# Fused mixing kernel, tail: a channel product in 16 matmuls per unit, and splitting work moved to GpSimd

## The diff under test

Each unit's channel product has 16 matmuls in place of 19. The outer tiles keep three matmuls each for their own block, and two each for the block from `ends`. For the middle tile, new weight tiles `ch_x` hold the high weights in one half of the output columns and the low weights in the other half, so one matmul with u_h gives both products; the product of the high weights with u_l takes a matmul with `ch_y`, half of whose columns are zero, and `ends` takes one matmul. These sums lie in banks 5 and 6, one for each batch, and their halves have to be added: ScalarE copies half of each bank across partitions into `crossed` (two copies of 64 x 384), VectorE adds twice (64 x 384) into bank 5, and then does its max and add for the middle tile. The outer tiles' max and add comes first on VectorE. u_l is computed by GpSimd from the third unit on, and `ends` is filled by four DMAs of the SyncE queue per unit. The transposed-product sums of both pairs gather in bank 7; the two matmuls with `spread` are gone, and copies by ScalarE with an add by VectorE take their place. In the excerpt, `NB` is 4 and the preparation of `ch_h`, `ch_l`, `ch_x` and `ch_y` earlier in the program has five ScalarE copies, three VectorE subtractions and two memsets in place of one copy and one subtraction.

```diff
-BLOCKS = [(0, 0), (1, 0), (0, 1), (1, 1), (2, 1), (1, 2), (2, 2)]
+BLOCKS = [(0, 0), (1, 0), (1, 2), (2, 2)]
+NB = len(BLOCKS)
+CH_PARTS = 5
...
+        ch_x = sb(early, "ch_x", [P, NB, P], F32R)
+        ch_y = sb(early, "ch_y", [P, 2, P], F32R)
...
-                    sp.wait_ge(tail_lo, 1)
+                    sp.wait_ge(tail_lo, CH_PARTS)
...
+            def load_ends(t):
+                hi, lo = u_h[:, t % 2, 1].bitcast(F32), u_l[:, t % 2, 1].bitcast(F32)
+                to = ends[:].bitcast(F32)
+                sp.wait_ge(uh_ready, t + 1)
+                sp.wait_ge(mix_ready, 2 if t == 2 else 2 * t)
+                sp.dma_start(to[0:64, 0], hi[0:64]).then_inc(ends_loaded[0], 16)
+                sp.dma_start(to[64:P, 1], hi[64:P]).then_inc(ends_loaded[1], 16)
+                sp.wait_ge(ul_ready, t + 1)
+                sp.dma_start(to[64:P, 0], lo[0:64]).then_inc(ends_loaded[0], 16)
+                sp.dma_start(to[0:64, 1], lo[64:P]).then_inc(ends_loaded[1], 16)
+
+            for t in range(2, TU):
+                load_ends(t)
+                if t == 2:
+                    sp.wait_ge(mix_ready, 4)
+                if t < 6:
+                    b = (0, 2, 1, 3)[t - 2]
+                    sp.dma_start(w1_raw[:, b], w1[:, b]).then_inc(w1_loaded[b], 16)
...
+            def split_u(t):
+                g, p = TAIL[t]
+                if 4 <= t < 8:
+                    pool.wait_ge(late_zero, t - 3)
+                pool.wait_ge(uh_ready, t + 1)
+                nc.gpsimd.tensor_tensor(u_l[:, t % 2], Y[:, TP * p:TP * (p + 1), g * GW:(g + 1) * GW],
+                                        u_h[:, t % 2].bitcast(F32), ALU.subtract).then_inc(ul_ready, 1)
+
+            zeros = (w1_l[64:P, 2], w1_l[0:64, 3], w2_y[:, 0, :, 64:P], w2_y[:, 1, :, 0:64])
+            for t in range(2):
                 load_ends(t)
             pool.wait_ge(acc_free, done)
-            for n, zero in enumerate((w1_l[64:P, 2], w1_l[0:64, 3], w2_y[:, 0, :, 64:P], w2_y[:, 1, :, 0:64])):
-                if n:
-                    pool.wait_ge(late_zero, n)
-                nc.gpsimd.memset(zero.bitcast(F32), 0.0).then_inc(late_zero, 1)
-            for t in range(3, TU):
-                load_ends(t)
+            for t in range(2, TU):
+                split_u(t)
+                if 3 <= t < 7:
+                    pool.wait_ge(ul_ready, t + 1)
+                    nc.gpsimd.memset(zeros[t - 3].bitcast(F32), 0.0).then_inc(late_zero, 1)
...
+            def cross(t):
+                act.wait_ge(mix_ready, 2 * t + 1)
+                if t:
+                    act.wait_ge(shared_sum, 2 * t)
+                for b, rows, other in ((5, slice(0, 64), slice(64, P)), (6, slice(64, P), slice(0, 64))):
+                    nc.scalar.activation(crossed[rows], bank[b][other, 0:GW], ACT.Copy).then_inc(cross_ready, 1)
...
+                for half in range(2):
+                    nc.scalar.activation(g_parts[p][:, half], bank[7][half * RANK:(half + 1) * RANK, 0:GW],
+                                         ACT.Copy).then_inc(g_copied, 1)
 
             def split_g(p):
                 act.wait_ge(g_summed, p + 1)
                 act.wait_ge(hid_free, 4)
-                nc.scalar.activation(g_s[:, p * GW:(p + 1) * GW], bank[G_BANK[p]][0:3 * RANK, 0:GW],
-                                     ACT.Copy).then_inc(gs_h, 1)
+                for rows in (slice(0, RANK), slice(2 * RANK, 3 * RANK)):
+                    nc.scalar.activation(g_s[rows, p * GW:(p + 1) * GW], g_parts[p][:, 0], ACT.Copy).then_inc(gs_h, 1)
...
                 if t == 14:
                     v_hi(0, 0)
-                    act.wait_ge(late_lo, 3)
-                    copy_g(0)
-                if t == 15:
+                if t == 16:
                     split_g(0)
                 if t == 20:
                     act.wait_ge(hid_free, 4)
                     u2_half_hi(0, 0, 0, slice(0, FW))
                 if t == 21:
                     u2_half_hi(0, 0, 1, slice(0, FW))
+                if t + 2 < TU:
+                    copy_u(t + 2)
                 if t >= 1:
                     copy_vt(t - 1)
-                if 3 <= t + 1 < TU:
-                    copy_ends(t + 1)
-                if t + 2 < TU:
-                    copy_u(t + 2)
-                if t == 0:
-                    copy_ends(2)
                 if 0 <= t - 4 < 9:
...
+            def sum_g(p):
+                dve.wait_ge(g_copied, 2 * (p + 1))
+                vec.tensor_tensor(g_parts[p][:, 0], g_parts[p][:, 0], g_parts[p][:, 1], ALU.add).then_inc(g_summed, 1)
+
             def g_lo(p):
-                dve.wait_ge(gs_h, p + 1)
-                lo = g_s[RANK:2 * RANK, p * GW:(p + 1) * GW]
-                vec.tensor_tensor(lo, bank[G_BANK[p]][RANK:2 * RANK, 0:GW], lo.bitcast(F32),
+                dve.wait_ge(gs_h, 2 * p + 1)
+                cols = slice(p * GW, (p + 1) * GW)
+                vec.tensor_tensor(g_s[RANK:2 * RANK, cols], g_parts[p][:, 0], g_s[0:RANK, cols].bitcast(F32),
                                   ALU.subtract).then_inc(gs_l, 1)
...
                 if t == 15:
                     v_lo(0, 0)
+                    sum_g(0)
                 if t == 16:
...
-                    for k, (tiles, sums) in enumerate(((slice(TP * p + 1, TP * p + 2), psum[:, 5:6, 0:GW]),
-                                                       (slice(TP * p, TP * p + TP, 2), psum[:, 3:5, 0:GW]))):
-                        dve.wait_ge(mix_ready, 2 * t + k + 1)
-                        y = Y[:, tiles, g * GW:(g + 1) * GW]
-                        vec.scalar_tensor_tensor(y, sums, 0.0, y, ALU.max, ALU.add).then_inc(mix_added, 1)
+                    dve.wait_ge(mix_ready, 2 * (t + 1))
+                    y = Y[:, TP * p:TP * p + TP:2, g * GW:(g + 1) * GW]
+                    vec.scalar_tensor_tensor(y, psum[:, 3:5, 0:GW], 0.0, y, ALU.max, ALU.add).then_inc(mix_added, 1)
+                    for e, rows in enumerate((slice(0, 64), slice(64, P))):
+                        dve.wait_ge(cross_ready, 2 * (t + 1))
+                        vec.tensor_tensor(bank[5][rows, 0:GW], bank[5 + e][rows, 0:GW], crossed[rows],
+                                          ALU.add).then_inc(shared_sum, 1)
+                    dve.wait_ge(shared_sum, 2 * (t + 1))
+                    y = Y[:, TP * p + 1, g * GW:(g + 1) * GW]
+                    vec.scalar_tensor_tensor(y, bank[5][:, 0:GW], 0.0, y, ALU.max, ALU.add).then_inc(mix_added, 1)
                 if t >= 1:
                     split_vt(t - 1)
-                if t + 2 < TU:
-                    split_u(t + 2)
...
+                if t == OF_PAIR:
+                    pe.wait_ge(g_copied, 2)
                 for r in range(KC):
                     pe.wait_ge(vt_lo, KC * t + r + 1)
-                    o = bank[6 + p][0:2 * RANK, 0:GW]
+                    o = bank[7][0:2 * RANK, 0:GW]
...
-            def spread_g(p):
-                pe.wait_ge(g_copied, p + 1)
-                mm(bank[G_BANK[p]][0:3 * RANK, 0:GW], spread[:], g_parts[p][:], start=True, stop=True).then_inc(g_summed, 1)
-
-            pe.wait_ge(tail_lo, 2)
+            pe.wait_ge(tail_lo, CH_PARTS + 1)
             for t in range(TU):
                 pe.wait_ge(ul_ready, t + 1)
                 uh, ul = u_h[:, t % 2], u_l[:, t % 2]
-                if t == 0:
-                    pe.wait_ge(acc_free, EVACS[NS - 2])
-                else:
+                pe.wait_ge(acc_free, EVACS[NS - 2])
+                if t:
                     pe.wait_ge(mix_added, 2 * t - 1)
-                for a, n in ((0, 2), (1, 3), (2, 4)):
-                    dst = bank[5][:, 0:GW]
-                    mm(dst, ch_h[:, n], uh[:, a], start=(a == 0), stop=False)
-                    mm(dst, ch_h[:, n], ul[:, a], start=False, stop=False)
-                    last = mm(dst, ch_l[:, n], uh[:, a], start=False, stop=(a == 2))
-                last.then_inc(mix_ready, 1)
-                if t:
-                    pe.wait_ge(mix_added, 2 * t)
-                for a, n in ((0, 0), (2, 6)):
+                for a, n in ((0, 0), (2, 3)):
                     dst = bank[3 + a // 2][:, 0:GW]
                     mm(dst, ch_h[:, n], uh[:, a], start=True, stop=False)
                     mm(dst, ch_h[:, n], ul[:, a], start=False, stop=False)
                     mm(dst, ch_l[:, n], uh[:, a], start=False, stop=False)
-                for e, n in ((0, 1), (1, 5)):
+                if t:
+                    pe.wait_ge(mix_added, 2 * t)
+                for e in range(2):
+                    if e and t > 16 and t < 20:
+                        pe.wait_ge(bank_out, t - 16)
+                    dst = bank[5 + e][:, 0:GW]
+                    mm(dst, ch_x[:, 3 * e], uh[:, 2 * e], start=True, stop=False)
+                    mm(dst, ch_y[:, e], ul[:, 2 * e], start=False, stop=False)
+                for e in range(2):
+                    if t < 2:
+                        pe.wait_ge(ends_hi, 2 * t + e + 1)
```

(93 more changed lines are left out.)

11 lines of the change are left out of this document (2 added, 9 removed).

## The program it belongs to

```python
x = causal_conv7(x, softmax(weight))                  # layer 1
theta = x @ w_theta                                   # layer 2, 192 x 192
y = w_tok_r @ (x * cos(theta)) + w_tok_i @ (x * sin(theta))   # 4224 x 4224 each
u = x + y
x = u + maximum(u @ w_ch, 0)                          # w_ch is 192 x 192
h = (x.T @ U @ V).T                                   # layer 3, rank 32
u = x + h
out = u + maximum(u @ w_ch1, 0) @ w_ch2               # 192 -> 768 -> 192
```

## Where the time went without the edit

| what | value |
|---|---|
| time, median of 3 runs | 2700.07 us (2699.1 to 2700.07) |
| profiled execution, span | 2698.0 us |
| PE busy | 2691.9 us (100%), 14117 matmuls |
| PE weight loads busy | 2494.4 us (92%) |
| DVE (VectorE) busy | 2160.8 us (80%), 2481 instructions |
| ACT (ScalarE) busy | 1082.1 us (40%) |
| POOL (GpSimd) busy | 218.4 us (8%) |
| granted TensorE clock | 9 tenths or more in all 40 slices |
| chain that ended last | PE 99%, DVE 1% |

### Its profile

One profiled execution on the slowest core, in us unless ns is written; L12 is line 12 of the kernel. 1 busy time (PEld: TensorE's weight loads), 2 busy tenths in 40 slices (PEclk: granted clock), 3 DMA queues, 4 the chain that ended last, 5 costly groups with the idle time before them and its releaser, 6 DMA issues.

```text
span 2698.0 us, 35271 instructions
## 1 busy us (share of the span) xinstructions
PE 2691.9 (100%) x14117; PEld 2494.4 (92%) x14117; DVE 2160.8 (80%) x2481; ACT 1082.1 (40%) x1493; POOL 218.4 (8%) x272
## 2 busy tenths in 40 slices
PE   9999999999999999999999999999999999999999
PEld 7999999999999999999999999999999998888888
DVE  7988988899799799888888997997766885665655
ACT  6544433433433333343333334334232663343333
POOL 0111001001011011010010010110110210000000
PEclk9999999999999999999999999999999999999999
DMA  6879678678687687696696686776873210000000
GB/s 219 205 186 229 166 209 197 167 206 195 175 206 188 179 204 178 183 221 162 190 209 166 200 200 175 204 176 176 208 184 109 59 36 25 25 36 34 29 36 32
DMA packets 106642, 417.12 MB, mean 155 GB/s; under 512 B 11408, under 2 KB 33648, under 8 KB 106480
## 3 DMA queue, kind: packets, MB, share of 16 engines
q0 software_dynamic: 35200, 155.73, 32.3%
q1 hardware_dynamic: 71280, 259.14, 27.2%
HBM read 371.57 MB, written 38.93 MB: 152 GB/s over the span
## 4 chain that ended last, share of the span: by engine, by line
PE 99%; DVE 1%; ACT 0%; issue 0%; DMA 0%; DVEq 0%
PE bank L1431 24%; PE bank L1436 24%; PE bank L1432 24%; PE bank L1545 2%; PE bank L1549 2%; PE bank L1547 2%; PE bank L1546 2%; PE bank L1548 2%; PE bank L1568 2%; PE bank L1567 2%; PE bank L1569 2%; PE bank L1574 2%; PE bank L1573 2%; PE bank L1466 1%; PE bank L1376 1%; PE bank L1372 1%
## 5 line engine op out<-in xcount | busy, mean ns | idle before, releaser
L1431 PE MATMUL bank<-w_h,z_op 128*128 128x448 f32 (+1 forms) x3465 | 1227.8, 354 | 0.7 <-ACT z_op L720 0.6
L1432 PE MATMUL bank<-w_l,z_op 128*128 128x448 f32 (+1 forms) x3465 | 1226.4, 354 | 0.0
L1436 PE MATMUL bank<-w_h,z_op 128*128 128x448 f32 (+1 forms) x3465 | 1199.6, 354 | 0.0
L666 ACT ACTIVATE w_h<-w_raw 128x1344 fp32r<-128x1344 f32 (+1 forms) x385 | 486.0, 1262 | 1011.4 <-PE bank L1436 864.7
L1431 PEld LDWEIGHTS bank<-w_h,z_op 128*128 128x128 f32 x3465 | 651.0, 188 | 42.1 <-issue 1.2
L1436 PEld LDWEIGHTS bank<-w_h,z_op 128*128 128x128 f32 x3465 | 650.7, 188 | 41.6
L1432 PEld LDWEIGHTS bank<-w_l,z_op 128*128 128x128 f32 x3465 | 651.0, 188 | 40.7
L1067 DVE TENSOR_TENSOR w_l<-w_raw,w_h 128x1344 fp32r<-128x1344 f32 (+1 forms) x385 | 567.0, 1473 | 62.3 <-ACT w_h L666 61.8
L627 POOL DMA_DIRECT2D w_raw<-in_w_tok x220 | 193.3, 903 | 1843.3 <-DVE w_l L1067 1107.3
L1294 DVE SCALAR_TENSOR_TENSOR hid_l<-bank,hid_h 128x472 fp32r<-128x472 f32 (+1 forms) x216 | 139.8, 647 | 185.5 <-ACT hid_h L920 183.4
L920 ACT ACTIVATE hid_h<-bank 128x472 fp32r<-128x472 f32 (+1 forms) x216 | 121.7, 563 | 278.3 <-PE bank L1549 277.9
(11 more groups left out here) (168 smaller groups left out, 2916.4 us busy)
## 6 DMA issues: line engine op xcount, KB each, us to landing
w_raw<-in_w_tok SPq DMA_DIRECT2D x220, 672.0 KB, 4.7
w_raw<-in_w_tok POOLq DMA_DIRECT2D x220, 672.0 KB, 6.7
z_raw<-z_out SPq DMA_DIRECT2D x85, 576.0 KB, 6.7
z_out<-zf SPq DMA_DIRECT2D x65, 384.0 KB, 5.9
x_win<-in_xin SPq DMA_DIRECT2D x21, 585.0 KB, 7.2
out<-res SPq DMA_DIRECT2D x16, 708.0 KB, 3.1
ends<-u_l POOLq DMA_DIRECT2D x44, 96.0 KB, 2.2
v_raw<-in_v SPq DMA_DIRECT2D x9, 177.0 KB, 3.7
```

Source lines behind the costliest of these rows:

```text
L666: nc.scalar.activation(w_h[:, s % WRING, :, 0:n], w_raw[:, SLOT[s], :, 0:n], ACT.Copy).then_inc(wh_ready, 1)
L1431: mm(to, zh, w_h[:, slot, k, 0:n], start=(k == 0 and not goes_on), stop=False, skip_group_check=goes_on)
L1432: mm(to, zh, w_l[:, slot, k, 0:n], start=False, stop=False, skip_group_check=goes_on)
L1436: return mm(to, zl, w_h[:, slot, k, 0:n], start=False, stop=(k == KC - 1), skip_group_check=goes_on)
```

## A guess before measuring

The prediction took TensorE to set the pace where the change acts. Of 13.0 us removed, some 10 us come back through waits and extra work, giving 2697 us from the kernel before, range 2687 to 2708 us.

## Timing with the edit

Change in run time: +0.37%.

| kernel | median | runs | ratio to the kernel before, 95% interval |
|---|---|---|---|
| before | 2700.07 us | 2699.10 to 2700.24 | |
| after | 2710.36 us | 2707.95 to 2710.58 | 1.0037, [1.0026, 1.0048] |

What follows compares the result with a forecast made beforehand.

Steps and rivals of the forecast that it cites:

- The gross gain: Tail: three matmuls fewer in each of 22 units remove 11.4 us, the two spread products 1.6 us, 13.0 us in all.
- ordinary units should keep TensorE busy: Ordinary tail units: TensorE needs 4.79 us, VectorE about 4.1 us with waits, leaving about 0.7 us.
- strongest way to the other side: Transfers of ends or GpSimd's subtraction exceed 3.75 us; 20 units wait 0.8 us each, the kernel takes about 2713 us.
- The low-rank units: Units 17 to 19: bank 6, shared with the low-rank product, makes each some 1.2 us too long, 3.6 us.
- the split of g: In the tail, the split of g waits for the copies of unit 16, costing 1.4 us.
- The rests of w1 and w2: Units 11 to 15: the w2 and w1 rests cost 2 to 3 us.
- Start and exit: First units on GpSimd cost 1 us; the tail's exit costs 2 us, as transposes wait for the crossed sum.

## Looking back

### Why the prediction was wrong

**The gross gain was right.** The forecast took 0.52 us of matmuls from each of 22 units and 1.6 us with the two spread products, 13.0 us. TensorE's matmuls kept their distance of 0.173 us, and in a version with all repairs together (a second buffer for `ends` and VectorE's extra work moved) units take 4.85 us against 5.31.

**The step that failed** is the sentence that, with VectorE at 4.1 us per unit, "ordinary units should keep TensorE busy". They do not: a unit lasts 5.21 us and not 4.79. VectorE's size was right (4.13 us), and it was the wrong engine to look at. The main cause of the slowdown lies in `ends`, a single buffer. TensorE releases it at the end of a unit, and the SyncE queue then issues four transfers in sequence: 0.46 + 3 x 0.60 us of issue with small gaps, and 2.15 us to the last landing, 4.05 us in all. Transposes, gather and ten matmuls fill only about 3.75 us of that, and from the weight load that waited to the next release are 1.16 us more. So the unit is 5.2 us even when TensorE gets more to do: two more matmuls per unit (7.6 us of work in all) left it at 5.21 us and cost the kernel 2.1 us, and with a second buffer the units fell to 4.85 us. In 15 units (call interval n the time from the transposes in unit n to those in unit n + 1: 2 to 14, 19 and 20) this takes 15 x 0.42 = 6.3 us of the 13. GpSimd's slower subtraction is not behind it: with u_l back on VectorE the kernel took 2720.47 us.

The forecast had named this as its strongest way to the other side, with 0.8 us per unit and 2713 us. The mechanism was right there, at half the size (0.4 us); that 2713 lies near the 2710.36 us measured is luck, as other terms brought the rest. It was priced from no row: the landing of one transfer was on the page, but nothing multiplied the issues. The kernel before could have told that GpSimd's two issues took 0.5 us each, and that TensorE needed the second half of `ends` only 4.6 us after the release. That is why the four transfers cost nothing when they alone are put into the kernel before (2701.21 us beside 2700.29).

**Late landings** were not foreseen. A chain without slack passes every delay on. Intervals 11 and 19 took 6.52 and 5.87 us, about 2.0 us more than their neighbours; the landings there took 3.7 and 3.0 us in place of 2.2. Profiles of three variants whose edit lies elsewhere lost 2.2 to 2.8 us in this way, mostly in intervals 3 and 7.

**The low-rank units** (16 to 19) were priced at 3.6 us for their shared bank 6 and 1.4 us for the split of g. Intervals 16 to 18 took 20.84 us against 3 x 5.0, so 5.8 us. Both terms are right in kind: with the low-rank add moved ahead of VectorE's splits intervals 17 and 18 fell by 0.9 us each, and with g split earlier interval 16 fell by 1.5 us.

**The rests of w1 and w2** were put at 2 to 3 us. Interval 15 shows 1.5 us over 4.79: VectorE's part of w1, and its work for v and g (0.63 and 0.55 us), which the forecast did not name, stand ahead of its max and add there. In interval 11 the late landing hides what the rests of w2 cost; with the second buffer they showed in interval 12 (6.30 us).

**Start and exit** were put at 1 and 2 us and took more. The start's 1 us was meant for GpSimd; what held TensorE there was VectorE. Unit 1 stands 1.14 and 0.41 us for VectorE's sums of unit 0, since it has no transposes yet to fill the time: up to the second group of transposes the kernel after takes 2.0 us longer than before and should have been 1.6 us shorter. The exit costs 2.23 us in the last interval, and 1.7 us from the last transposes to the first matmul of the next stage (4.89 us against 3.22). Of these, 1.46 us are the lower clock: in four variants without it this stretch took 3.43 us. (In the table the stretch to the end shows only 0.92 us more, since the second spread product left it further on.)

**The sum.** 13.0 us were removed, and nearly 24 us came back in this profile where the forecast had 10: some 6 from the transfers, 2 from late landings, 6 from the low-rank units, 1.5 from the rests, 3.5 at the start, 4 at the exit and 0.8 ahead of the tail. Of the 14 us missed, more than half is the loop through `ends` and the landings on it (6.3 + 2.0 us); the start and the exit are most of the rest.

**Why single repairs brought so little.** The second buffer alone, the earlier add alone and the earlier split of g alone each brought 1.9 to 2.0 us, with runs that overlap with those of the kernel after. In the kernel with the other repairs the second buffer brought 7.7 us. The profiles show time that ran into the next wait, the lower clock behind a pause that one repair leaves in place, and late landings in other units; how much of the difference each is worth in the medians was not measured. With all repairs the kernel takes 2696.93 us, 0.9987 of the kernel before [0.9979, 0.9996]. So the idea of 16 matmuls does pay, by about 3 us of its 13. What is left in its profile is the start, the exit, low-rank units of 5.55 to 5.60 us, and VectorE, busy 91% of a middle stretch of the tail.

### What to carry to other kernels

Before pricing removed work, write down each loop that passes through a single buffer, from its release through every issue and landing to its last use. A unit cannot be shorter than the longest such loop, and cutting matmuls between release and use only turns them into a wait. Count a DMA in such a loop with its issue time, once for each transfer in sequence: here four small ones took 1.9 us to issue before the last could begin its 2.15 us. And test a change of this kind with the repairs together, since repairs made one at a time hide one another's worth.

### What the runs showed of the hardware

**The clock can fall after a short pause, and often does not.** After the 2.07 us pause at the exit the kernel after shows a granted clock of 0.50 (1.2 GHz) for about 3 us. Six of the kernels profiled have a pause of 2.05 to 2.07 us there; the lower level followed in three of them, and in the other three the clock stayed at 1.00. In the five kernels with ten matmuls in the pause it stayed at 1.00 each time, which hints at an effect of the filling and does not show it. The 1.77 us pause ahead of the first low-rank product occurs in seven of the kernels profiled; the lower level followed in four of them (interval 16 at 8.58 to 9.08 us) and not in the other three, the kernel after (7.92 us) among them. A variation of this kind between profiles of nearly the same code is no effect of an edit.

**Late landings go with an instruction fetch.** The DMA view of interval 10 (kernel after, 2159 to 2164 us), where landings took their usual time:

```profile
q1 hardware_dynamic: 320, 0.39, 32.8%
...
ends<-u_l SPq DMA_DIRECT2D x2, 96.0 KB, 2.2
```

and of interval 11 (2164 to 2170 us), where TensorE waited 1.36 us for the last landing:

```profile
q1 hardware_dynamic: 320, 0.39, 27.7%
q8 instruction: 1, 0.02, 1.0%
...
ends<-u_l SPq DMA_DIRECT2D x2, 96.0 KB, 3.7
```

In interval 19 one packet of the same queue goes with a landing of 3.0 us, and the same pair is in two windows of the variant with a second buffer (3.2 and 3.1 us). In the twelve profiled kernels that fill `ends` from SyncE alone, from interval 5 on, 652 transfers had no such packet beside them: they landed in 2.14 us in the median, and 3 of them took over 2.5 us. Of the 106 that had one, 69 took over 2.5 us, up to 3.9. A packet does not always cost: in the tail one comes every 16 to 30 us in every kernel, and those of intervals 7 and 15 of the kernel after delayed no landing. That the packet sits in front of the data on one of the DMA engines is argued from this; no run took the fetch away.

**VectorE waited for GpSimd.** In the kernel after, in order of time:

```profile
2183.57 2.70 POOL L665 TENSOR_TENSOR u_l<-Y,u_h 128x1152 fp32r<-128x1152 f32 x1 [2.98 <-ACT u_h L840]
...
2185.69 1.40 DVE L1248 TENSOR_TENSOR w_l<-w_raw,w_h 64x768 fp32r<-64x768 f32 x1
```

VectorE's subtraction of two SBUF inputs started 0.58 us before GpSimd's ended and took 1.40 us; the same one took 0.96 us in the kernel before, with no GpSimd work beside it. The Trainium skill ("SBUF — State Buffer", section "SBUF: two separate sides") says that such an operation and a GpSimd operation that reads SBUF exclude each other for a whole instruction; the trace agrees, with 0.44 us lost. Three more subtractions of this kind began 0.21 to 0.28 us before GpSimd's end and took 0.07 to 0.15 us longer than in the kernel before. The sums that read PSUM and one SBUF tile ran beside GpSimd at their usual 0.56 us.
